# Where the gated weights are split into halves: a moved preparation in a linear-attention and two-feed-forward kernel

## The chip, the cores and the metric

One core of a Trainium2 chip runs the whole program. The metric is the device time of one execution in microseconds (us). The kernel before took 1247.94 us (median of 3 runs, 1246.14 to 1252.79). The engines are named as the profile names them: PE (TensorE matmul), DVE (VectorE), ACT (ScalarE), POOL (GpSimd) and SP (SyncE). "SPq" and "ACTq" are the DMA issues of SP and ACT.

## What is computed

Three stages follow each other, all in float32. First comes a recurrent attention with a decaying state, for 4 batches, 8 heads, 768 steps and head size 40:

```python
for t in range(S):
    y[:, :, t] = einsum('bhd,bhde->bhe', r_t, state)
    Sa = einsum('bhde,bhe->bhd', state, a_t)
    state = state * w_t - einsum('bhd,bhe->bhde', Sa, b_t) + einsum('bhd,bhe->bhde', v_t, k_t)
```

Its output, as 3072 tokens of width 320, goes through a gated feed-forward `(sigmoid(x @ w_gate) * (x @ w_val)) @ w_out` with hidden width 1536, and then through a second one, `h = x @ w_in; (h * sigmoid(1.702 h)) @ w_out2`, with hidden width 2048.

## The kernel before, in words

**Attention in slots.** The 768 steps are cut into 24 chunks of 32 steps. The engines walk in step over slots c = -8 to 24, each engine with its own hand-written order of operations. In slot c the recurrence of chunk c runs, the score matrices of chunk c+4 (`ca`) are made, and the decay products of chunk c+5 or c+6 (`turn_w`, `winv`) are made. A triangular inverse is solved for two chunks at once by `substitute`, 30 steps over two slots on POOL; for the first three pairs POOL makes 17 steps and DVE the last 13, so DVE has them in slots -1, 1 and 3.

**The queue of SP.** SP issues nearly all loads, in a fixed order. In slot c it issues 8 `winv` spreads (`spread_winv(c+5)`, which waits for DVE's reciprocal at the start of slot c), 4 loads of w, 8 of r, 8 of v, 4 of a and 8 of k and b: 40 DMAs. POOL's `scale_a` at the start of a slot waits for the a that SP loaded in the slot before, and POOL's substitution stands behind it.

**The gated feed-forward among the slots.** Its work is 72 units n: 6 token tiles of 512 tokens, each with 12 column blocks f of 128. Unit n is gate(n) (8 matmuls), val(n) (8) and, two units later, contract (8). Units 0 to 59 sit in slots 5 to 24, three a slot (`here(c, i)`); the last 12 come after the attention. PE runs gate, ACT the sigmoid, PE val, DVE the product h, ACT h_hi (`high`), DVE h_lo (`low`).

**The halves of the weights.** Products in float32 are made from a high and a low half of each operand. The halves of gate and value weights of one block lie in `gv` (768 KB), those of the output weights in `wo` (320 KB), each a ring of three buffers.

Before, a preparation makes all halves in slots -3 to 3, two blocks at a time: ACT loads the raw weights (`load_raw`, L679, seven DMAs) and makes the high halves (`prepare`, L668), DVE makes the low halves (`prepare`, L805), and SP stores both to `gv_t` and `wo_t` in DRAM (`keep`, L219, four DMAs a slot, the last of SP's slot). There is one raw buffer, `stage` with the first part of `x2_out`, so `load_raw` waits for DVE, and the second block of `prepare` waits for the store of the block three before it:

```python
        def prepare(g):
            act.wait_ge(raw_loaded, 16 * 7 * (g + 1))
            for i in range(2):
                f = 2 * g + i
                if f >= 3:
                    act.wait_ge(prep_stored[f % 3], 32 * (f // 3))
```

From slot 4 on SP loads the halves back from DRAM for every unit, also for the first tile: six loads in slot 4, then one of gv a unit and, from unit 2 on, one of wo a unit (`stream`). `stage` also holds the sigmoid and h of the feed-forward.

**SBUF.** `nat_kb` and `wex` are rings of KEPT = 8 chunks, `nat_w` is a ring of 3.

Of the kernel before, what the change touches and what calls it, by code (L numbers as in the profile page):

```python
# [4 lines left out]
def whole(nc, ctx, ps, r, k, v, w, a, b, w_gate, w_val, w_out, w_in2, w_out2, out, gv_t, wo_t, x2_t, x2_out, stage, x2_stored, moe):  # L5
# [20 lines left out]
    KEPT = LEAD + 4  # L26
# [10 lines left out]
    GV, VAL, WO = 4 * KT * T, 2 * KT * T, HD + REST + 2 * T  # L37
    PREP = -2
# [9 lines left out]
    nat_w = sb("nat_w", [T, 3, HD])  # L48
# [56 lines left out]
    raw_loaded, prep_hi, prep_lo = sem("raw_loaded"), sem("prep_hi"), sem("prep_lo")  # L105
    prep_stored = [sem(f"prep_stored{i}") for i in range(3)]
# [81 lines left out]
    def _(sp):  # L188
        def load_gv(n):
            if n < NT:  # L190
                if n < 3:
# [4 lines left out]

        def load_wo(n):
            if n < NT:
                if n < 3:
# [1067 lines left out]
```

## Time and profile before

| what | value |
|---|---|
| median of the runs | 1247.94 us |
| the profiled execution | 1248.56 us, span 1246.9 us |
| busy share of the span: PE, DVE, ACT, POOL | 87%, 47%, 35%, 40% |
| busy time of the DVE, ACT, POOL | 582.9, 437.7, 497.9 us |
| chain that ended last: PE, SPq, DVE | 72%, 9%, 7% |

All durations of the prediction come from the profiled execution, whose time lies 1.7 us over its span (what is ahead of the first and behind the last instruction) and 0.6 us over the median. A slot is found in the trace by ACT's copy `p_nat<-ps` (L708), once a slot, or by SP's first spread (L239). A row of the timeline gives start, duration, engine, line, operation, tiles and count, and in brackets how long the engine had been idle and on what.

### The profile page before, as it was taken

How to read it: one execution, taken by the hardware profiler on the slowest of the kernel's cores; microseconds unless marked ns; L12 is line 12 of the kernel's file. 1: busy time of each engine (PE TensorE's matmuls, PEld its weight loads, DVE VectorE, ACT ScalarE, POOL GpSimd, SP SyncE). 2: the span in 40 equal slices, each digit the busy share in tenths (PEclk: the TensorE clock that was granted, in tenths of full speed). 3: DMA queues.
4: the chain of work that ended last, by engine and by line, in shares of the span. 5: the costliest groups of instructions: out<-in, count | busy, mean ns of one | idle time of the engine just before them, and what ended most of it. 6: DMA issues, size and time to landing. Idle time of an engine off the chain costs nothing.

```text
span 1246.9 us, 39689 instructions
## 1 busy us (share of the span) xinstructions
PE 1078.8 (87%) x17160; PEld 903.9 (72%) x17160; DVE 582.9 (47%) x886; ACT 437.7 (35%) x726; POOL 497.9 (40%) x755
## 2 busy tenths in 40 slices
PE   2324454689999999999999999999999999999998
PEld 2314444567777777777777777777799999999997
DVE  6346565554546455655553442323344343434343
ACT  2423333333434343443444222224333333333332
POOL 3527262567576668575756820026211010101000
PEclk9998666799999999999999999999999999999999
DMA  6375654656567656666664445479411010100000
GB/s 126 61 218 121 157 148 119 213 109 176 146 157 189 160 156 160 182 166 161 157 170 138 139 137 155 145 226 321 138 35 34 15 47 0 46 0 21 0 21 21
DMA packets 213919, 152.49 MB, mean 122 GB/s; under 512 B 167552, under 2 KB 188032, under 8 KB 213760
## 3 DMA queue, kind: packets, MB, share of 16 engines
q1 hardware_dynamic: 201504, 142.65, 42.0%
q10 hardware_dynamic: 12256, 7.51, 2.2%
q8 instruction: 126, 2.06, 0.7%
q14 instruction: 33, 0.27, 0.1%
HBM read 120.98 MB, written 21.23 MB: 114 GB/s over the span
## 4 chain that ended last, share of the span: by engine, by line
PE 72%; SPq 9%; DVE 7%; issue 3%; POOL 3%; DMA 3%; ACT 2%; DVEq 0%; ACTq 0%; POOLq 0%
PE ps L424 6%; PE ps L1131 5%; PE ps L1130 5%; PE ps L1129 4%; PE ps L426 4%; PE ps L425 4%; PE ps L413 4%; PE ps L1149 4%; PE ps L1148 4%; PE ps L1150 3%; SPq L239 3%; PE ps L464 3%; PE ps L466 2%; PE ps L465 2%; PE ps L427 2%
## 5 line engine op out<-in xcount | busy, mean ns | idle before, releaser
L167 POOL TENSOR_TENSOR ws<-ws,tmp 128x84 f32<-128x84 f32 (+10 forms) x321 | 188.9, 588 | 25.1
L164 POOL TENSOR_TENSOR tmp<-ws 128x84 f32<-128x84 f32 (+10 forms) x321 | 179.0, 558 | 22.3
L424 PE MATMUL ps<-x_a,gv 128*128 128x512 f32 x288 | 125.9, 437 | 17.3 <-DVE stage L784 11.5
L967 POOL CAST x_a<-x_in 128x1536 f32 (+1 forms) x6 | 8.8, 1467 | 322.0 <-PE ps L1152 190.6
L1211 DVE TENSOR_TENSOR g<-sig,ps 128x512 f32<-128x512 f32 x96 | 66.1, 688 | 134.6 <-ACT sig L1190 134.6
L1131 PE MATMUL ps<-wo_hi,gv 128*128 128x320 f32 x384 | 118.7, 309 | 0.0
L1130 PE MATMUL ps<-wo_lo,gv 128*128 128x320 f32 x384 | 118.5, 309 | 0.0
L1129 PE MATMUL ps<-wo_hi,gv 128*128 128x320 f32 x384 | 118.2, 308 | 0.0
L426 PE MATMUL ps<-x_a,gv 128*128 128x512 f32 x288 | 114.1, 396 | 0.0
L425 PE MATMUL ps<-x_l,gv 128*128 128x512 f32 x288 | 113.6, 395 | 0.0
L1190 ACT ACTIVATE sig<-ps 128x512 f32<-128x512 f32 x96 | 57.6, 600 | 147.2 <-PE ps L1152 147.2
L654 ACT CAST h_hi<-stage 128x512 fp32r<-128x512 f32 x72 | 44.8, 622 | 163.8 <-DVE stage L784 163.4
L1199 DVE TENSOR_TENSOR gv<-g,gv 128x512 fp32r<-128x512 f32 x96 | 70.4, 734 | 66.1 <-ACT gv L1178 66.1
L784 DVE TENSOR_TENSOR stage<-stage,ps 128x512 f32<-128x512 f32 x72 | 49.5, 688 | 101.8 <-PE ps L428 86.9
L790 DVE TENSOR_TENSOR h_lo<-stage,h_hi 128x512 fp32r<-128x512 f32 x72 | 69.6, 967 | 48.0 <-ACT h_hi L654 48.0
L1178 ACT CAST gv<-g 128x512 fp32r<-128x512 f32 x96 | 59.7, 622 | 72.6 <-DVE g L1211 72.6
L424 PEld LDWEIGHTS ps<-x_a,gv 128*128 128x128 f32 x288 | 54.4, 189 | 32.5 <-issue 22.3
L355 POOL TENSOR_TENSOR nat_kb<-nat_kb,winv_kb 128x640 f32<-128x640 f32 x24 | 41.2, 1718 | 90.9 <-DMA winv_kb<-winv 90.9
L861 DVE SCALAR_TENSOR_TENSOR wide_vu<-ps,take_u,nat_v 128x320 f32<-128x320 f32 x48 | 24.2, 547 | 112.4 <-PE ps L516 112.4
L647 ACT ACTIVATE stage<-ps 128x512 f32<-128x512 f32 x72 | 43.1, 598 | 93.6 <-PE ps L428 93.6
L1149 PE MATMUL ps<-x_l,wi_hi 128*128 (+1 forms) x192 | 75.8, 395 | 0.0
L1148 PE MATMUL ps<-x_a,wi_hi 128*128 (+1 forms) x192 | 75.6, 394 | 0.0
(128 smaller groups left out, 2390.7 us busy)
## 6 DMA issues: line engine op xcount, KB each, us to landing
gv<-gv_t SPq DMA_DIRECT2D x72, 768.0 KB, 5.7
wo<-wo_t SPq DMA_DIRECT2D x72, 320.0 KB, 3.4
gv_t<-gv SPq DMA_DIRECT2D x12, 768.0 KB, 4.9
winv_kb<-winv SPq DMA_DIRECT2D x192, 40.0 KB
nat_w<-w_dram SPq DMA_DIRECT2D x96, 40.0 KB, 2.2
nat_v<-v_dram SPq DMA_DIRECT2D x192, 20.0 KB, 2.0
nat_r<-r_dram SPq DMA_DIRECT2D x192, 20.0 KB, 3.4
wo_t<-wo SPq DMA_DIRECT2D x12, 320.0 KB, 5.1
```

Source lines behind the costliest of these rows:

```text
L164: engine.tensor_tensor(tmp[:, 0:below, 0:j], ws[:, j + 1:C, j:j + 1].to_broadcast([T, below, j]), ws[:, j:j + 1, 0:j].to_broadcast([T, bel ...
L167: engine.tensor_tensor(ws[:, j + 1:C, 0:j], ws[:, j + 1:C, 0:j], tmp[:, 0:below, 0:j], ALU.add).then_inc(step, 1)
L424: mm(out, hi[:, cols], x_a[:, at0, m], start=m == 0, stop=False)
L425: mm(out, hi[:, cols], x_l[:, at0, m], start=False, stop=False)
L426: mm(out, lo[:, cols], x_a[:, at0, m], start=False, stop=False)
L790: vec.tensor_tensor(h_lo[:, n % 2], h, h_hi[:, n % 2].bitcast(F32), ALU.subtract).then_inc(lo_done, 1)
L1129: mm(acc, g_hi[:, f % HB, rows], wo_hi[:, f], start=(f == 0), stop=False)
L1130: mm(acc, g_hi[:, f % HB, rows], wo_lo[:, f], start=False, stop=False)
L1131: ins = mm(acc, g_lo[:, f % HB, rows], wo_hi[:, f], start=False, stop=(f == NF - 1))
L1148: mm(h, wi_hi[:, k, cols], xa[k], start=(k == 0), stop=False)
L1149: mm(h, wi_hi[:, k, cols], xl[k], start=False, stop=False)
L1199: nc.vector.tensor_tensor(g_lo[:, f % HB], g[:, f % 2], g_hi[:, f % HB].bitcast(F32), ALU.subtract).then_inc(s["lo_done"], 1)
```

## The change

The store to DRAM stays, since tiles 1 to 5 still load the halves, but the splitting moves. It is now done piece by piece in units n = -2 to 11 (`splits(c, i)`), that is from the second third of slot 4 to the end of slot 8. In unit n ACT and DVE split the gv of block n+2 and the wo of block n+1. PE's first tile reads `gv` and `wo` as they were split, and waits for `gv_lo` and `wo_lo` instead of for loads; the 12 gv and 12 wo loads of the first tile are gone. SP stores in unit n the gv of block n+1 and the wo of block n. The raw buffers are doubled; ACT issues the first two raw loads at the ends of slots 0 and 1, and the other four inside `split` in units 0, 2, 4 and 6 (slots 5, 5, 6 and 7), once DVE has made the low halves it needs. To make room, KEPT goes from 8 to 7, `nat_w` from 3 buffers to 2, and some tiles of the later stages share storage.

```diff
-    KEPT = LEAD + 4
+    KEPT = LEAD + 3
-    PREP = -2
+    FIRST = -2
-    nat_w = sb("nat_w", [T, 3, HD])
+    nat_w = sb("nat_w", [T, 2, HD])
+    def splits(c, i):
+        n = (c - BEGIN) * PER_SLOT + i
+        return n if FIRST <= n < NF else None
...
         def load_gv(n):
-            if n < NT:
+            if NF <= n < NT:
+                sp.wait_ge(val_done, n - 2)
+                if n < NF + 3:
+                    sp.wait_ge(gv_stored[n % 3], 16 * NF // 3)
...
+        def keep(n):
+            if n is None:
+                return
+            if 0 <= n + 1 < NF:
+                sp.wait_ge(gv_lo, n + 2)
+                sp.dma_start(gv_t[n + 1], gv[:, (n + 1) % 3].bitcast(F32)).then_inc(gv_stored[(n + 1) % 3], 16)
+            if n >= 0:
+                sp.wait_ge(wo_lo, n + 1)
+                sp.dma_start(wo_t[n], wo[:, n % 3].bitcast(F32)).then_inc(wo_stored[n % 3], 16)
         def stream(c, i):
+            keep(splits(c, i))
             n = here(c, i)
...
         def load_w(n):
-                upto(sp, w_turned, n - 2)
+                upto(sp, w_turned, n - 1)
...
-        keep(0)
         load_w(5)
...
-        keep(1)
         load_a(sp, 5)
         for c in range(NC + 1):
-            if c == BEGIN - 1:
-                for n in range(3):
-                    load_gv(n)
-                    load_wo(n)
-            if c - PREP < NF // 2:
-                keep(c - PREP)
...
         def gate(n):
-            pe.wait_ge(ld_gv[n % 3], 16 * (n // 3 + 1))
+            if n < NF:
+                pe.wait_ge(gv_lo, n + 1)
+            else:
+                pe.wait_ge(ld_gv[n % 3], 16 * ((n - NF) // 3 + 1))
...
+        def split(n):
+            f = n + 2
+            if f < NF:
+                g = f // 2
+                act.wait_ge(raw_gv[g % 2], 16 * 6 * (g // 2 + 1))
+                if f >= 3:
+                    act.wait_ge(val_done, f - 2)
+                    act.wait_ge(gv_stored[f % 3], 16 * (f // 3))
+                for m in range(2):
+                    ins = copy(hi, raw_tile(g, m)[:, :, f % 2 * T:(f % 2 + 1) * T])
+                ins.then_inc(gv_hi, 1)
+            f = n + 1
+            if 0 <= f < NF:
+                act.wait_ge(raw_wo[g % 2], 16 * (g // 2 + 1))
+                if f >= 3:
+                    act.wait_ge(con_done, f - 2)
+                    act.wait_ge(wo_stored[f % 3], 16 * (f // 3))
+                copy(wo[:, f % 3, HI12:], raw_o[:, g % 2, f % 2, 0:2 * T])
+                copy(wo[:, f % 3, HI3:HI12], raw_o[:, g % 2, f % 2, 2 * T:]).then_inc(wo_hi, 1)
+            if n >= 0 and n % 2 == 0:
+                load_raw(n // 2 + 2)
         def load_raw(g):
-            upto_all(act, prep_lo, 2 * g)
+            if g >= NF // 2:
+                return
+            if g >= 2:
+                act.wait_ge(gv_lo, 2 * (g - 2) + 2)
+                act.wait_ge(wo_lo, 2 * (g - 2) + 2)
...
             high(here(c, 0))
+            split(splits(c, 0))
             sigmoid(here(c, 1))
...
-            if 1 <= c + 1 - PREP < NF // 2:
-                load_raw(c + 1 - PREP)
             high(here(c, 1))
+            split(splits(c, 1))
             sigmoid(here(c, 2))
...
-            if 0 <= c + 1 - PREP < NF // 2:
-                prepare(c + 1 - PREP)
+            split(splits(c, 2))
+            if 0 <= c < 2:
+                load_raw(c)
```

The last `split` above is ACT's. DVE's waits for `gv_hi` and `wo_hi` and makes the low halves of the same blocks by two subtractions for gv and two for wo. It is called on DVE here:

```diff
             low(here(c - 1, 2))
+            split(splits(c - 1, 2))
...
             low(here(c, 0))
+            split(splits(c, 0))
...
-            if 0 <= c - PREP < NF // 2:
-                prepare(c - PREP)
...
             low(here(c, 1))
+            split(splits(c, 1))
```

## Rows read from the trace of the kernel before

**Rows 1.** The page's slices: granted clock of PE in 40 equal slices.
```profile
PEclk9998666799999999999999999999999999999999
```

**Rows 2.** Windows: length, busy us of PE, PEld, DVE, ACT, POOL; clock; DMA share; GB/s.
```profile
341.20:370.60 29.40, 29.25 (x636) 23.34 (x637) 15.24 (x22) 11.75 (x19) 21.04 (x35) 1.00 0.61 161
275.00:285.00 10.00, 9.46 (x88) 7.07 (x88) 3.15 (x3) 2.34 (x4) 4.87 (x12) 0.50 0.93 224
```

**Rows 3.** Timeline of ACT: the copy that marks slot 0, and slot 6.
```profile
102.74 0.42 ACT L708 COPY p_nat<-ps 128x320 f32<-128x320 f32 x1
...
280.20 0.43 ACT L708 COPY p_nat<-ps 128x320 f32<-128x320 f32 x1 [0.27 <-PE ps L499]
```

**Rows 4.** The chain that ended last, from 55 to 330 us, by line.
```profile
by line: SPq L239 7.4%; issue 7.0%; SPq L255 6.9%; SPq L246 6.2%; DVE ws L167 5.3%; DVE xt L164 5.2%; PE ps L413 4.1%; SPq L230 3.5%; POOL ws L167 3.2%; POOL tmp L164 2.9%; DMA wo_t<-wo 2.8%; PE ps L424 2.6%; SPq L184 2.5%; SPq L178 2.4%; D
```

**Rows 5.** Timeline of SP's DMA issues, ahead of slot 0 and in slots 0, 4, 5.
```profile
72.82 0.58 SPq L223 DMA_DIRECT2D gv_t<-gv  x1
...
76.12 3.56 SPq L230 DMA_DIRECT2D nat_w<-w_dram  x4
...
101.56 4.95 SPq L239 DMA_DIRECT2D winv_kb<-winv  x8
...
119.55 1.91 SPq L178 DMA_DIRECT2D nat_a<-a_dram  x4
...
126.20 0.44 SPq L223 DMA_DIRECT2D gv_t<-gv  x1
...
225.19 5.66 SPq L239 DMA_DIRECT2D winv_kb<-winv  x8
...
246.42 3.09 SPq L178 DMA_DIRECT2D nat_a<-a_dram  x4
...
254.58 5.49 SPq L239 DMA_DIRECT2D winv_kb<-winv  x8
...
262.23 0.45 SPq L195 DMA_DIRECT2D gv<-gv_t  x1
...
278.77 1.44 SPq L203 DMA_DIRECT2D wo<-wo_t  x1
```

**Rows 6.** ACT's high halves by line: their time, and what ACT waited for ahead of them.
```profile
L676 ACT CAST gv<-stage x24: 507/508/514, 41.6 to 192.9; 128x384 fp32r<-128x384 f32 x24
...
  DMA wo_t<-wo: 27.1, 4
```

**Rows 7.** Timeline of POOL: first and last operation of slot 5.
```profile
251.24 0.87 POOL L349 TENSOR_TENSOR nat_a<-nat_a,wex 128x320 f32<-128x320 f32 x1 [5.70 <-DMA nat_a<-a_dram]
...
272.55 0.25 POOL L167 TENSOR_TENSOR ws<-ws,tmp 128x30 f32<-128x30 f32 x1
```

**Rows 8.** Timeline of PE: the first matmul of gate(3), at the start of slot 6.
```profile
275.54 0.77 PE L424 MATMUL ps<-x_a,gv 128*128 128x512 f32 x1 [5.39 <-DVE stage L784]
```

**Rows 9.** Timeline of DVE: the reciprocal that opens slot 4.
```profile
223.02 2.14 DVE L853 RECIPROCAL winv<-winc 128x320 f32<-128x320 f32 x1
```

**Rows 10.** Timeline of ACT's DMA issues: first and last of the seven of load_raw(3).
```profile
114.20 0.37 ACTq L685 DMA_DIRECT2D stage<-moe_w_gate_dram  x1
...
117.61 0.60 ACTq L688 DMA_DIRECT2D x_out<-moe_w_out_dram  x1
```

**Rows 11.** By line: two of these seven issues, four of the low halves (min/median/max ns).
```profile
L687 ACTq DMA_DIRECT2D stage<-moe_w_gate_dram x12: 497/612/2726, 9.3 to 174.0; - x12
L812 DVE TENSOR_TENSOR gv<-stage,gv x24: 536/551/1025, 57.7 to 204.3; 128x384 fp32r<-128x384 f32 x24
```

**Rows 12.** Timeline of slot 8, ACT: the second and third sigmoid.
```profile
351.17 0.60 ACT L647 ACTIVATE stage<-ps 128x512 f32<-128x512 f32 x1 [1.24 <-PE ps L428]
...
361.41 0.60 ACT L647 ACTIVATE stage<-ps 128x512 f32<-128x512 f32 x1 [0.84 <-PE ps L428]
```

**Rows 13.** Timeline of slot 8, PE: the first matmul of the second and third val.
```profile
356.15 0.50 PE L424 MATMUL ps<-x_a,gv 128*128 128x512 f32 x1
...
364.79 0.50 PE L424 MATMUL ps<-x_a,gv 128*128 128x512 f32 x1
```

More of the change, by code:

```diff
@@ L36, in whole @@
     LAG = 2
[L37 to L38 removed]
+    VAL, HI3, HI12 = 2 * KT * T, HD, HD + REST
+    FIRST = -2
     buffers = ExitStack()
@@ L86, in whole @@
     EXPAND, ACC = 4, (5, 6, 7)
-    ld_w = [sem(f"ld_w{i}") for i in range(3)]
+    ld_w = [sem(f"ld_w{i}") for i in range(2)]
     ld_a = [sem(f"ld_a{i}") for i in range(3)]
@@ L104, in whole @@
     x_hi, x_lo = sem("x_hi"), sem("x_lo")
-    raw_loaded, prep_hi, prep_lo = sem("raw_loaded"), sem("prep_hi"), sem("prep_lo")
-    prep_stored = [sem(f"prep_stored{i}") for i in range(3)]
+    raw_gv, raw_wo = [sem(f"raw_gv{i}") for i in range(2)], [sem(f"raw_wo{i}") for i in range(2)]
+    gv_hi, gv_lo, wo_hi, wo_lo = (sem(n) for n in ("gv_hi", "gv_lo", "wo_hi", "wo_lo"))
+    gv_stored, wo_stored = [sem(f"gv_stored{i}") for i in range(3)], [sem(f"wo_stored{i}") for i in range(3)]
     ld_gv, ld_wo = [sem(f"ld_gv{i}") for i in range(3)], [sem(f"ld_wo{i}") for i in range(3)]
@@ L466, in contract @@
                 mm(ps[:, ACC[m]], hi, h_lo[:, n % 2], **last)
-            both = weights[:, 2 * T:HD + REST]
+            both = weights[:, 2 * T:HI12]
             mm(ps[:, ACC[2]], both, h_hi[:, n % 2], **st)
@@ L820, in turn_w @@
                 upto(dve, scanned, n)
-                vec.transpose(w_turn[:, :, 1:], blocks(nat_w[:, n % 3])).then_inc(w_turned, 1)
+                vec.transpose(w_turn[:, :, 1:], blocks(nat_w[:, n % 2])).then_inc(w_turned, 1)
                 dve.wait_ge(w_turned, n + 1)
@@ L1034, in second @@
     wo_hi, wo_lo = (sb(f"wo2_{x}", [P, NF, DM], F32R) for x in ("hi", "lo"))
-    raw_i, raw_o = sb("raw_i2", [P, 2, KT * FG * P]), sb("raw_o2", [P, 2, FG, DM])
+    raw_i = sb("raw_i2", [P, 2, KT * FG * P])
+    raw_o = moe["spare"][:, 0:2 * FG * DM].rearrange("p (b f c) -> p b f c", b=2, f=FG)
     x_in, x_a, x_l = sb("x2_in", [P, KT, TT]), sb("x2_a", [P, 2 * KT, TT], F32R), sb("x2_l", [P, 2 * 2, TT], F32R)
-    sig, g, o_nat = sb("sig2", [P, 2, TT]), sb("g2", [P, 2, TT]), sb("o_nat", [P, NJ, DM])
+    sig, g, o_nat = moe["pair"], sb("g2", [P, 2, TT]), sb("o_nat", [P, NJ, DM])
     over = moe["gv"].rearrange("p a b -> p (a b)")[:, 0:2 * HB * TT].rearrange("p (x h t) -> p x h t", x=2, h=HB)
@@ L1236, in build @@
         x2_out = sb("x2_out", [P, KT, TT])
-        stage = sb("stage", [P, 2, KT * FG * P])
+        stage = sb("stage", [P, 2, 2, KT * FG * P])
         moe = dict(x_a=sb("x_a", [P, 2, KT, TT], F32R), x_l=sb("x_l", [P, 2, 2, TT], F32R), gv=sb("gv", [P, 3, 4 * KT * P], F32R),
                    wo=sb("wo", [P, 3, H * D + (H * D - 2 * P) + 2 * P], F32R), h_hi=sb("h_hi", [P, 2, TT], F32R),
-                   h_lo=sb("h_lo", [P, 2, TT], F32R), rest=sb("rest", [H * D - 2 * P, TT]))
-        moe = {n: t[:] for n, t in moe.items()}
+                   h_lo=sb("h_lo", [P, 2, TT], F32R), rest=stage[0:H * D - 2 * P, 0, 0, 0:TT],
+                   spare=stage[:, 1].rearrange("p a b -> p (a b)"), pair=sb("pair", [P, 2, TT]))
+        moe = {n: t if n in ("rest", "spare") else t[:] for n, t in moe.items()}
         ps = ctx.enter_context(nc.psum_tensor("ps", [P, 8, TT], F32))
```

83 lines of the change are left out of this document (38 added, 45 removed).

## The prediction

> **What bounds the kernel now.** I read the page's slices first, then the windows, then the chain of the early slots, and last the timelines of the engines in it. The slices of the granted clock show where PE is not the bound: the 4th to 8th slice, that is from about 100 to 250 us, lie at 6 to 8 tenths, and all from the 9th on at 9 or more [rows 1]. A window over slot 8 shows PE busy for 29.25 of 29.4 us at full clock [rows 2]. From slot 6 to the end PE is the bound and its work does not change. So the change can win only ahead of gate(3), at 275.54 us [rows 8], and lose only by holes that it makes in PE's row behind that.
>
> Slots 0 to 5 take 280.20 - 102.74 = 177.5 us, 29.6 each [rows 3], with little for PE to do. The chain of waits from 55 to 330 us names SP's issues of winv, v, r and w (L239, L255, L246, L230), DVE's substitution (L167, L164) and, at 2.8%, the landing of the store of wo [rows 4]. SP's own timeline says why: from the first spread of slot 0 (101.56) to its first store (126.20) it issues 40 DMAs in 24.6 us without a pause [rows 5]. Behind them stand the four stores of the preparation, and behind their landing stands ACT: 27.1 us in 4 waits of its high halves went to the store of wo [rows 6]. So a slot is SP's pass plus a piece of the preparation. In slot 5 the end comes from POOL: it starts when the last nat_a has landed (251.24, issued from 246.42), and ends its substitution at 272.80 [rows 5, 7]. DVE's transpose of the inverse and its product follow, and PE begins gate(3) after 5.39 us of idleness [rows 8].
>
> **What it removes, step by step.**
>
> 1. Ahead of slot 0. The stores of the first two blocks stand in SP's queue right ahead of the load of w for the next `turn_w`: 76.12 - 72.82 = 3.3 us [rows 5]. They go. The next four stores go too, but behind them SP then waits for DVE's reciprocal anyway. Gain 3.3: the first spread of slot 0 moves from 101.56 to 98.3.
>
> 2. Slots 0 to 3. Before, SP needs 225.19 - 101.56 = 123.6 us for four passes [rows 5]. Without stores and without ACT's waits for them a pass is bare issue. Bounds: 24.6 us in slot 0, with raw loads beside it, and in slot 5 278.77 - 254.58 = 24.2 less the two gv loads in it (one at 262.23, its like some 10 us later, about 0.5 each), 23.2 us [rows 5]. I take 24.0, since slots 0 and 1 still have a raw load each. Four passes are 96 us. Gain 27.6, and 25.2 to 30.8 from the bounds. The other links of the ring have room: DVE's reciprocal of the next slot must be done when SP ends its pass, and the compute part of a slot without preparation is some 15 to 20 us, but DVE's substitution in slots 1 and 3 has to start after POOL's. That is the place where this step may fail.
>
> 3. Slot 4. Before, nat_a is issued 246.42 - 225.19 = 21.2 us after the spread, six loads of halves among them; in slot 0 it is 119.55 - 101.56 = 18.0 [rows 5]. The new slot 4 has one store at its end. Gain 3.2. POOL's slot 5 then begins at 251.24 - (3.3 + 27.6 + 3.2) = 217.1, and ends 21.6 us later at 238.7.
>
> 4. The other way into slot 6. From the reciprocal that opens slot 4 (223.02) to PE's last matmul ahead of its idle time (275.54 - 5.39 = 270.15) it is 47.1 us [rows 8, 9]. If SP is the bound of slot 4, that reciprocal starts no later than 192, so PE is done by 239 at the latest, and ACT's new work in slot 5 (step 6) adds up to 5. That is level with POOL's 238.7. I charge 1 us. Gate(3) moves from 275.54 to 242.4. Gain so far 33.1.
>
> 5. The shorter rings. `load_w` and `load_kb` wait for one chunk later than before. Both stand behind the wait for the reciprocal of slot c, which DVE runs after the transpose and the y of slot c-1 that they need. Cost 0; if that order did not hold, SP would stop in each slot. The 24 removed loads lie in DMA time and in SP's spare time; slots 5 to 8 get as many stores. Cost and gain 0.
>
> **What it adds.**
>
> 6. Raw loads in ACT's order. Seven issues took 117.61 + 0.60 - 114.20 = 4.0 us [rows 10], and single ones of them up to 2.7 instead of 0.6 [rows 11]. Unit 0 and unit 2 have theirs in slot 5, where PE waits for POOL anyway; unit 2's delays `p_nat` of slot 6, but PE has then 10 us of work at half clock [rows 2] ahead of it. Units 4 and 6 lie in the stretch bound by PE. There ACT has its high halves to make (gv 2 x 0.51 [rows 6]; wo has 320 columns against 768, by the same rate 0.5 in all: 1.5), waits for DVE's low halves (about 1.5 more), and then issues for 4.0. In slot 8's times the idle 0.84 ahead of the third sigmoid means that ACT was free at 360.57 [rows 12]; the sigmoid would end at 360.57 + 1.5 + 1.5 + 4.0 + 0.6 = 368.2 against val at 364.79 [rows 13]: PE stands 3.4 us in slot 6. For unit 6 in slot 7 it is 349.93 + 1.5 + 2.0 + 4.0 + 0.6 = 358.0 against 356.15 [rows 12, 13]: 1.9 us. Sum 5.3. A jam of the queue such as the 2.7 us would add 2 to 4 to each; I take 6.5, from 4 to 13.
>
> 7. The halves themselves. In each of 12 units ACT gets 1.5 us and DVE four subtractions, 2 x 0.55 for gv [rows 11] and by the same rate 0.5 for wo, 1.6 in all. ACT is idle 1.24 or 0.84 ahead of its sigmoid [rows 12] and the sigmoid ends 4.4 and 2.8 us ahead of val [rows 12, 13], so ACT's part is hidden by PE's gate and scores. DVE is busy 15.2 of 29.4 us [rows 2]; 4.9 more fit, but they stand in front of `lkt` and `svu`, which PE awaits. Bounds: 0, and 12 x 1.6 = 19 if every one of them counted. I take 2, near the lower end, as the waits of both that I can place end before PE comes to them.
>
> A rule speaks against this step. The subtractions were 0.54 us at best and 1.03 at worst [rows 11], and POOL is busy in 21.0 of 29.4 us of slot 8 [rows 2]. The Trainium skill (SBUF — State Buffer, section "SBUF: two separate sides") says that an operation of VectorE with two inputs in SBUF and one of GpSimd that reads SBUF lock a port pair against each other for a whole instruction. The spread of the row agrees. By it the 48 subtractions would come at about 1.0 us instead of 0.55.
>
> 8. The clock. PE's idle 5.4 us are followed by 10 us at a granted clock of 0.50, the level of 1.2 GHz, from 275 to 285 [rows 2, 8], which costs 5 us. I expect the same once more: no change. If PE comes to slot 6 without a pause, 5 us are won; if the holes of step 6 make such a stretch each, up to 10 are lost. The Trainium skill (TensorE: Matmul & The Clock Gate, section "Part 1: The HAM clock gate") says that the half rate is the default and that activity releases it, which is what these rows show; it would speak for the loss.
>
> **The sum.** 1248.6 - 3.3 - 27.6 - 3.2 + 1.0 + 6.5 + 2.0 = 1224.0 us. It is made against the profiled execution; the median of the runs lies 0.6 lower, too little to matter. 0.5%, some 6 us, is about what a measurement of this kernel can tell from no change.
>
> **The rivals.**
>
> A, the forecast: SP's bare pass bounds slots 0 to 4. 1224, own range 1217 to 1232. Chance 0.58.
>
> B, the solve bounds instead: POOL's first part of a pair starts only when the nat_a of the slot before has landed, and DVE's 13 steps and PE's scores follow, so that slots 0 to 3 average about 27 us. For it: the substitution has 10.5% of the chain [rows 4]. Against: it waited for SP's loads at its start. Then step 2 gains 15.6 and the time is 1236. Chance 0.16.
>
> C, it wins more: passes of 23.2 us (3 more), no half clock (5), raw loads half hidden (3). 1213. Chance 0.10.
>
> D, slower: a ring of three between SP, ACT and PE. ACT may write block f only when the store of block f-3 has landed, and that store stands in SP's queue behind up to 16 loads of r and v; by step 4 SP enters slot 5 well behind DVE. If SP keeps that lag through slots 5 to 8, each of the 9 blocks from f=3 on waits, ACT holds its sigmoid, and PE stands. It decides from 24.6 / 9 = 2.7 us a block; at 4 us a block it is 1224 + 36 = 1260. Against: stores of unit n-2 are issued at least a third of a slot earlier, and SP's pass of 28 us is shorter than PE's 29.4. Chance 0.07.
>
> E, no change in effect: the early slots are bound by something that I read as slack, for instance POOL, so that the time stays within a few us: 1247. Chance 0.05.
>
> F, the port rule: each of the 48 subtractions costs its 1.0 us minus 0.55 more, holds up POOL's operations as long, and stands in PE's way in full: 48 x 0.45 = 22 more. 1246. Chance 0.04.
>
> **How the numbers follow.** Faster by over 0.5% (under 1241.7) are A, B and C and a third of E and F: 0.87. The rest of E and F is within 0.5%: 0.06. Slower is D: 0.07. The range takes in A, B and C with their bounds and leaves out D, E and F: 1210 to 1241.
>
> **What would show it.** Right: SP's spreads in slots 0 to 4 follow each other at 23 to 25 us with no pause; `p_nat` of slot 6 near 246 instead of 280.20; PE's row with a hole of 2 to 4 us each in slots 6 and 7 ahead of a val, ended by ACT's sigmoid, and slots of 29.4 us from 8 on. Wrong in step 2: pauses in SP's row ahead of L239, ended by DVE's reciprocal. Wrong in step 6 or 7: more or longer holes on PE in slots 5 to 8, with a wait for DVE's subtraction or a store behind them. Wrong in step 8: half clock in other stretches than one at the start of slot 6.

## The result, and the profile after

| what | before | after |
|---|---|---|
| median of the runs | 1248.70 us (1246.14 to 1252.79, 5 runs) | 1238.81 us (1237.06 to 1242.03, 5 runs) |
| ratio, 95% interval | 1 | 0.9921 (0.9894 to 0.9948) |
| span of the profiled execution | 1246.9 us | 1236.1 us |

The change makes the kernel 0.8% faster, 10 us where 24 were forecast. The direction was right and the range from 1210 to 1241 holds the time, but the gain is less than half of what the sum gave. By the number alone this would be rival B, with its 1236; by the passes of SP below, 24.8 us against B's 27, it is not. I look first at where the two traces part. A slot is again marked by ACT's copy `p_nat`, now L734: slots 0, 5, 6, 8 and 9 of the kernel after, from ACT's timeline.

```profile
81.50 0.43 ACT L734 COPY p_nat<-ps 128x320 f32<-128x320 f32 x1
...
213.01 0.43 ACT L734 COPY p_nat<-ps 128x320 f32<-128x320 f32 x1
...
253.02 0.42 ACT L734 COPY p_nat<-ps 128x320 f32<-128x320 f32 x1
...
326.07 0.42 ACT L734 COPY p_nat<-ps 128x320 f32<-128x320 f32 x1
...
355.37 0.42 ACT L734 COPY p_nat<-ps 128x320 f32<-128x320 f32 x1
```

In [rows 3] slot 6 begins at 280.20; here it does at 253.02, 27 us earlier. At slot 8, which began at 341.2 [rows 2], the lead is 15.1 us, and at the end of the span 10.8. So there are three accounts: what the slots ahead of gate(3) win, what slots 5 to 7 give back, and what is lost later.

**Ahead of gate(3).** SP's timeline after has the first spread of slots 0 and 4, and PE's timeline the first matmul of gate(3), which is [rows 8] after the change.

```profile
97.19 1.78 SPq L250 DMA_DIRECT2D winv_kb<-winv  x3
...
196.51 3.80 SPq L250 DMA_DIRECT2D winv_kb<-winv  x6
```

```profile
244.90 0.47 PE L427 MATMUL ps<-x_a,gv 128*128 128x512 f32 x1
```

Four passes took 196.51 - 97.19 = 99.3 us, 24.8 each, where [rows 5] had 123.6 and the forecast 96. Gate(3) moved from 275.54 to 244.90: 30.6 us won of the 33.1 forecast. This part is nearly what was expected. SP issues from 97.19 to 221.82 without a pause, the sign that the forecast had named for its step 2. At the start of slot 2 its row, and DVE's reciprocal that the spread waits for, are:

```profile
146.76 0.46 SPq L194 DMA_DIRECT2D nat_kb<-b_dram  x1
147.31 5.95 SPq L250 DMA_DIRECT2D winv_kb<-winv  x8
```

```profile
142.91 2.15 DVE L888 RECIPROCAL winv<-winc 128x320 f32<-128x320 f32 x1
```

The reciprocal ended at 145.06, 2.2 us before the spread began. So SP's queue sets these passes, but with little room to the next path. The chain of waits from 95 to 200 us, by line, runs along that path:

```profile
by line: issue 16.8%; PE ps L416 16.0%; DVE xt L173 10.7%; DVE ws L176 8.2%; PE ps L525 6.2%; PE ps L567 6.2%; PE ps L516 6.1%; ACT lc L770 4.9%; ACT vut L749 4.7%; ACT kbt L743 2.9%; PE ps L499 2.6%; PE ps L632 2.5%; PE ps L555 2.2%; PE ps
```

The lines of SP, first in [rows 4], are gone from the front, and DVE's substitution (L173, L176) has 18.9%. Single executions differ here: in the traces of the seven kernels below that leave the first slots alone (experiments 1, 2, 3, the first kernel of 8, and 9 but for its second), a pass took 24.9 to 26.5 us.

**Behind gate(3).** Windows over slots 5 to 9, and over three stretches right behind holes of PE, with the columns of [rows 2]:

```profile
213.01:253.02 40.01, 33.34 (x635) 26.05 (x635) 24.37 (x36) 15.07 (x31) 29.27 (x52) 0.83 0.64 170
253.02:289.49 36.47, 30.22 (x620) 23.45 (x621) 20.29 (x30) 15.48 (x32) 22.13 (x29) 0.86 0.69 203
289.49:326.07 36.58, 33.33 (x636) 26.11 (x637) 24.12 (x37) 15.15 (x31) 18.60 (x36) 0.86 0.54 150
326.07:355.37 29.30, 29.15 (x636) 23.23 (x637) 20.98 (x30) 13.49 (x25) 16.06 (x23) 1.00 0.55 167
355.37:386.22 30.85, 29.27 (x636) 23.33 (x637) 17.54 (x26) 12.86 (x22) 19.64 (x33) 1.00 0.69 177
253.50:263.00 9.50, 9.50 (x208) 7.73 (x209) 4.20 (x6) 4.53 (x9) 3.31 (x4) 0.82 0.63 203
282.01:286.60 4.59, 4.59 (x72) 3.25 (x72) 0.69 (x1) 0.61 (x2) 3.00 (x5) 0.57 1.09 291
307.52:317.40 9.88, 9.88 (x144) 7.38 (x144) 5.96 (x11) 6.79 (x15) 2.85 (x10) 0.54 0.63 182
```

Slots 6 and 7 take 36.5 us each; before they took 31.6 and 29.4. From gate(3) to `p_nat` of slot 8 it is 326.07 - 244.90 = 81.2 us against 341.2 - 275.54 = 65.7: 15.5 us given back. PE's timeline shows the places; these are all its pauses of over 1 us between 240 and 380 us.

```profile
253.50 1.12 PE L525 MATMUL ps<-p_nat,xt 32*32 32x40 f32 x64 [3.09 <-ACT p_nat L734]
...
276.84 0.79 PE L632 MATMUL ps<-nat_kb,svu 64*32 64x40 f32 x64 [1.19 <-DVE svu L934]
...
282.01 0.80 PE L427 MATMUL ps<-x_a,gv 128*128 128x512 f32 x1 [4.38 <-ACT pair L654]
...
307.52 0.79 PE L427 MATMUL ps<-x_a,gv 128*128 128x512 f32 x1 [3.10 <-ACT pair L654]
```

Together 11.8 us. ACT's timeline shows what is behind them: first the seven issues of unit 2 ahead of `p_nat` of slot 6, then all of unit 4, that is the high halves, 3.2 us of waiting for DVE's low halves, the seven issues in 5.0 us, and only then the sigmoid (`pair`, L654).

```profile
247.86 0.38 ACTq L712 DMA_DIRECT2D stage<-moe_w_gate_dram  x1
...
251.82 0.60 ACTq L715 DMA_DIRECT2D x_out<-moe_w_out_dram  x1
...
271.71 0.92 ACT L688 CAST gv<-stage 128x384 fp32r<-128x384 f32 x2
...
272.85 0.24 ACT L698 CAST wo<-x_out 128x64 fp32r<-128x64 f32 x1
276.27 0.38 ACTq L712 DMA_DIRECT2D stage<-moe_w_gate_dram  x1
...
278.52 2.10 ACTq L714 DMA_DIRECT2D stage<-moe_w_val_dram  x2
280.65 0.61 ACTq L715 DMA_DIRECT2D x_out<-moe_w_out_dram  x1
281.36 0.60 ACT L654 ACTIVATE pair<-ps 128x512 f32<-128x512 f32 x1 [8.28 <-issue]
```

The rest of the account is the clock. It reads 0.82, 0.57 and 0.54 right behind the holes, the last two close to the lower level of 1.2 GHz. A stretch in which PE is busy loses (1 - clock) of its length: 1.7, 2.0 and 4.5 us, 8.2 in all, against 9.46 x 0.50 = 4.7 in the stretch of [rows 2]. (What the clock loses inside a hole, as while PE stands ahead of 282.01, costs nothing more.) So the clock costs 3.5 us more than before, and 11.8 + 3.5 = 15.3 is nearly all of the 15.5. The Trainium skill (TensorE: Matmul & The Clock Gate, section "Part 1: The HAM clock gate") says that the half rate is the default and that activity releases it; by that rule each hole can cost more than its own length, and these windows agree.

There is no wait left at gate(3): PE comes to it at 244.90 without a pause and at full clock. One reason stands in slot 5. The seven issues of unit 0 hold ACT from 224.01 to 228.54, the sigmoid comes behind them, and PE waits for it; behind that, PE's row runs at half clock.

```profile
224.01 0.41 ACTq L712 DMA_DIRECT2D stage<-moe_w_gate_dram  x1
...
228.64 0.60 ACT L654 ACTIVATE pair<-ps 128x512 f32<-128x512 f32 x1 [7.63 <-issue]
```

```profile
229.29 0.79 PE L427 MATMUL ps<-x_a,gv 128*128 128x512 f32 x1 [2.32 <-ACT pair L654]
```

```profile
229.29:235.00 5.71, 5.71 (x73) 4.41 (x73) 1.93 (x4) 5.58 (x11) 4.38 (x7) 0.50 0.96 301
```

**Later.** From slot 9 to the end another 4.3 us go: 1.2 in slot 9, 1.3 in slot 11 and 1.7 in slot 22. Slot 9 has a hole that had none before: DVE waits for POOL's solve, and PE's row waits for DVE's product. DVE's timeline, and PE's:

```profile
380.71 1.25 DVE L951 STREAM_TRANSPOSE xt<-ws 128x1024 f32<-128x1024 f32 x1 [2.34 <-POOLq L383]
```

```profile
383.38 0.47 PE L427 MATMUL ps<-x_a,gv 128*128 128x512 f32 x1 [1.21 <-DVE pair L811]
```

Slot 11 has one more of 1.4 us. Slot 22 has no new hole; its clock reads 0.94, where it was 1.00. The windows, after and before:

```profile
736.75:766.36 29.61, 27.89 (x544) 21.79 (x545) 8.62 (x15) 6.75 (x12) 0.00 (x0) 0.94 0.49 151
```

```profile
749.42:777.37 27.95, 26.45 (x544) 20.75 (x545) 8.63 (x15) 6.77 (x11) 0.00 (x0) 1.00 0.51 158
```

No run ties this third part to the change. The three accounts, 30.6 - 15.5 - 4.3, give the 10.8 us of the spans.

### The profile page after: what moved, and what is told of

It reads as the page before. It is cut to its first block, busy times and chain, and to the rows that moved or that the text cites. A ratio compares the mean times of both kernels' runs of the same rounds, so it can differ in the third digit from the quotient of the medians.

```text
span 1236.1 us, 39702 instructions
## 1 busy us (share of the span) xinstructions
PE 1086.4 (88%) x17160; PEld 909.0 (74%) x17160; DVE 586.6 (47%) x886; ACT 436.8 (35%) x738; POOL 492.1 (40%) x755
## 4 chain that ended last, share of the span: by engine, by line
PE 74%; DVE 6%; SPq 4%; issue 4%; POOL 4%; ACT 3%; DMA 2%; ACTq 2%; DVEq 0%; POOLq 0%
PE ps L427 6%; PE ps L416 5%; PE ps L429 5%; PE ps L1167 5%; PE ps L1166 5%; PE ps L428 5%; PE ps L1165 5%; PE ps L1185 4%; PE ps L1184 4%; PE ps L1186 4%; PE ps L473 3%; PE ps L430 2%; PE ps L431 2%; PE ps L474 2%; PE ps L475 2%
## 5 line engine op out<-in xcount | busy, mean ns | idle before, releaser
L176 POOL TENSOR_TENSOR ws<-ws,tmp 128x84 f32<-128x84 f32 (+10 forms) x321 | 190.4, 593 | 25.2
L173 POOL TENSOR_TENSOR tmp<-ws 128x84 f32<-128x84 f32 (+10 forms) x321 | 176.1, 549 | 22.3
L427 PE MATMUL ps<-x_a,gv 128*128 128x512 f32 x288 | 128.0, 444 | 22.9 <-ACT pair L654 12.9
L1247 DVE TENSOR_TENSOR g<-pair,ps 128x512 f32<-128x512 f32 x96 | 66.0, 687 | 134.7 <-ACT pair L1226 134.7
L429 PE MATMUL ps<-x_a,gv 128*128 128x512 f32 x288 | 116.5, 404 | 0.0
L428 PE MATMUL ps<-x_l,gv 128*128 128x512 f32 x288 | 116.2, 403 | 0.0
L1226 ACT ACTIVATE pair<-ps 128x512 f32<-128x512 f32 x96 | 57.5, 599 | 147.5 <-PE ps L1188 147.5
L661 ACT CAST h_hi<-pair 128x512 fp32r<-128x512 f32 x72 | 44.7, 621 | 168.3 <-DVE pair L811 167.8
L811 DVE TENSOR_TENSOR pair<-pair,ps 128x512 f32<-128x512 f32 x72 | 49.5, 688 | 110.5 <-PE ps L431 102.1
L817 DVE TENSOR_TENSOR h_lo<-pair,h_hi 128x512 fp32r<-128x512 f32 x72 | 60.6, 842 | 46.3 <-ACT h_hi L661 46.3
L654 ACT ACTIVATE pair<-ps 128x512 f32<-128x512 f32 x72 | 43.0, 597 | 111.6 <-PE ps L431 82.3
L358 POOL TENSOR_TENSOR nat_kb<-nat_kb,winv_kb 128x640 f32<-128x640 f32 x24 | 37.6, 1568 | 99.7 <-DMA winv_kb<-winv 99.7
L1165 PEld LDWEIGHTS ps<-wo_hi,gv 128*128 128x128 f32 x384 | 72.1, 188 | 3.7
```

The costliest lines, as they stand in the source:

```text
L173: engine.tensor_tensor(tmp[:, 0:below, 0:j], ws[:, j + 1:C, j:j + 1].to_broadcast([T, below, j]), ws[:, j:j + 1, 0:j].to_broadcast([T, bel ...
L176: engine.tensor_tensor(ws[:, j + 1:C, 0:j], ws[:, j + 1:C, 0:j], tmp[:, 0:below, 0:j], ALU.add).then_inc(step, 1)
L427: mm(out, hi[:, cols], x_a[:, at0, m], start=m == 0, stop=False)
L428: mm(out, hi[:, cols], x_l[:, at0, m], start=False, stop=False)
L429: mm(out, lo[:, cols], x_a[:, at0, m], start=False, stop=False)
L1165: mm(acc, g_hi[:, f % HB, rows], wo_hi[:, f], start=(f == 0), stop=False)
```

## The experiments

All ratios are against the kernel before, timed on the same chip; the kernel after stands at 1238.8 us.

**1. The raw loads, later in ACT's order.** The seven issues leave `split` and stand behind the next sigmoid.

```diff
-            if n >= 0 and n % 2 == 0:
+        def refill(n):
+            if n is not None and n >= 0 and n % 2 == 0:
                 load_raw(n // 2 + 2)
...
+            refill(splits(c - 1, 2))
             if real(ca):
                 act.wait_ge(pe_at, ca + 1)
...
             sigmoid(here(c, 1))
+            refill(splits(c, 0))
...
                 widen(ca + 1)
+            refill(splits(c, 1))
             high(here(c, 2))
```

> The changed kernel with its four later raw loads moved in ACT's order from the end of split to places where ACT need not wait for DVE: behind the next sigmoid (units 0, 6), behind the widening of kb (unit 4), behind the copy of the turned state in the next slot (unit 2). Nothing else differs. Theory 1 (the holes on PE in slots 5 to 7 come from ACT's stand between high and sigmoid, that is from the wait for the low halves plus seven issues): the holes of 3.1, 4.4 and 3.1 us ahead of u, val and val vanish, one or two half-clock stretches go with them; from gate(3) to the copy p_nat of slot 8 it takes 68 to 71 us instead of 81, and the time is 1224 to 1230. Theory 2 (the splitting itself, on DVE's port and in front of the score masks, holds up PE): the stretch stays at 78 us or more and the time at 1235 or more.

Measured: 1235.29 us (1231.63 to 1236.73), ratio 0.990 (0.9872 to 0.9929). The early slots, which the edit does not touch, were slower in this profile (26.5 us a pass, gate(3) at 250.2), so I compare from gate(3) on. The 4.4 us hole at the sigmoid is gone, and from gate(3) to slot 8 it is 73.8 us instead of 81.2. But a hole of 1.8 us came where ACT's copy `rt` now stands behind the issues, one of 2.1 in slot 6 and one of 0.9 at `svu`, and slot 9 grew from 30.8 to 34.3 us. Half of what slots 5 to 7 won was lost again there. Stretch and time both lie above the 68 to 71 us and the 1224 to 1230 that I expected.

**2. No raw loads, and 3. hardly any halves.** The second kernel drops `load_raw(2)` to `(5)`, the third also cuts the copies and subtractions of blocks 3 to 11 to four columns.

```diff
         def load_raw(g):
-            if g >= NF // 2:
+            if g >= 2:
                 return
...
+                    cols = T if f < 3 else 4
+                    ins = copy(hi[:, :, 0:cols], raw_tile(g, m)[:, :, f % 2 * T:f % 2 * T + cols])
```

> The changed kernel without the raw loads of blocks 4 to 11; the halves of these blocks are made from the raw weights of blocks 0 to 3, so this part of the computation is left out, while all copies, subtractions and stores of halves stay. Theory 1 (raw loads in ACT's order are the cost): gate(3) to p_nat of slot 8 takes 67 to 70 us, time 1222 to 1228. Theory 2 (the halves are the cost): 78 us or more, time 1235 or more.

> As the run without raw loads of blocks 4 to 11, and in addition the copies and subtractions of blocks 3 to 11 touch only 4 columns of each piece: their work is left out, their order and semaphores stay. The difference to the run without raw loads is the price of making the halves. Theory 1: 1 to 3 us, since ACT and DVE have it in their idle time. Theory 2 (port and masks): 8 us or more.

Measured: 1229.78 us (1226.24 to 1232.62), ratio 0.9856 (0.9828 to 0.9883), and 1227.50 us (1226.40 to 1232.55), ratio 0.9857 (0.9825 to 0.9889). The raw loads cost 9 us of the kernel's time; 1229.78 is a little over the expected 1222 to 1228. The second kernel makes the halves of blocks 4 to 11 from the raw weights of blocks 0 to 3, so only the loads are missing. The difference for the halves themselves is 2.3 us by the medians and nothing by the ratios, which is under what these runs can tell. In the second kernel gate(3) to slot 8 is 64.8 us, as short as before the change, though all halves are still made there. Its windows over slot 6 and slot 9:

```profile
253.16:283.58 30.42, 29.22 (x636) 23.22 (x637) 19.76 (x34) 15.49 (x32) 20.19 (x32) 1.00 0.54 155
...
343.03:382.86 39.83, 32.17 (x636) 25.23 (x637) 18.31 (x26) 12.89 (x22) 20.64 (x36) 0.91 0.71 187
```

Slot 6 is at full clock without raw loads, so the extra half clock of the kernel after came from the holes. What is left of it stands where it did before the change, behind a wait at gate(3). That wait is back in the kernels whose raw loads are moved or left out while SP still loads a: it is 3.79 us in experiment 1, and here are the first matmuls of gate(3) in experiment 2 and in the third kernel of experiment 9.

```profile
248.94 0.77 PE L427 MATMUL ps<-x_a,gv 128*128 128x512 f32 x1 [5.65 <-DVE pair L811]
```

```profile
246.09 0.77 PE L430 MATMUL ps<-x_a,gv 128*128 128x512 f32 x1 [4.43 <-DVE pair L818]
```

Slot 9 takes 39.8 us: a new wait, larger than the one it followed. PE's timeline of the same kernel in slot 9:

```profile
353.85 0.50 PE L427 MATMUL ps<-x_a,gv 128*128 128x512 f32 x1 [3.04 <-DMA gv<-gv_t]
...
378.67 0.76 PE L427 MATMUL ps<-x_a,gv 128*128 128x512 f32 x1 [4.28 <-DVE pair L811]
```

Both come from SP: the product waits for POOL's solve, and POOL, idle for 11.2 us, started when the last a had landed at 354.7. SP's timeline has the spreads of slots 8 and 9 and the loads of gv block 13 and of a:

```profile
321.42 7.06 SPq L250 DMA_DIRECT2D winv_kb<-winv  x8
...
345.46 0.86 SPq L203 DMA_DIRECT2D gv<-gv_t  x1
346.37 3.72 SPq L187 DMA_DIRECT2D nat_a<-a_dram  x4
...
356.28 1.15 SPq L250 DMA_DIRECT2D winv_kb<-winv  x2
```

This pass takes 34.9 us against a slot of 29.3, since slot 8 has the last stores and already the first loads of halves.

**4. Four more DMAs on SP.** In slots 0 to 3 the load of w is followed by four copies of w to a spare place in DRAM.

```diff
+                if 7 <= n < 11:
+                    for i in range(B):
+                        sp.dma_start(moe["spare_t"][4 * (n - 7) + i], steps_of(w, i, n)).then_inc(more, 16)
```

> The changed kernel with 4 more DMAs in SP's queue in each of slots 0 to 3, right behind the loads of w: they copy the same steps of w to a spare DRAM tensor that nobody reads. Theory 1 (SP's bare pass bounds slots 0 to 4): each pass grows by 2 to 2.5 us, the first spread of slot 4 comes 8 to 10 us later (205 instead of 196.5), gate(3) 8 to 10 us later (253 to 255) and the time is 1247 to 1249. Theory 2 (POOL's solve or the compute part bounds these slots): gate(3) moves by under 3 us and the time by under 3 us.

Measured: 1249.66 us (1242.65 to 1253.65), ratio 1.001 (0.9989 to 1.0031). Four passes took 114.7 us, 15.3 more than in the kernel after, where I had expected 8 to 10, and the whole took 10.8 us more. So SP's queue binds when it gets longer. Slot 9 is 35.7 us here, so not all of the 10.8 need come from the first slots.

**5. The kernel before with the shorter rings.** KEPT 7 and two buffers of `nat_w`, nothing else.

```diff
-    KEPT = LEAD + 4
+    KEPT = LEAD + 3
-    nat_w = sb("nat_w", [T, 3, HD])
+    nat_w = sb("nat_w", [T, 2, HD])
-                upto(sp, w_turned, n - 2)
+                upto(sp, w_turned, n - 1)
```

> The kernel before with the shorter rings alone (KEPT 7, nat_w 2, and their waits one chunk later). By step 5 of the prediction the time does not change: 1246 to 1251. Rival: SP stops in each slot for the buffer that comes free later, and the time grows by 5 us or more.

Measured: 1248.58 us (1244.58 to 1251.22), ratio 0.9992 (0.9976 to 1.0007). The rings are free, as forecast.

**6. Loads of a by ACT in slots 0 to 3.** The reverse of the fourth: SP's pass has four issues fewer.

```diff
             if real(n):
-                load_a(sp, n)
+                if c > 3:
+                    load_a(sp, n)
...
+            if 0 <= c <= 3:
+                load_a(act, c + LEAD + 2)
```

> The changed kernel with the four loads of a in slots 0 to 3 issued by ACT, behind its copy of kbt, instead of by SP. SP's pass there has 36 DMAs instead of 40, and a is issued some 5 us after the start of the slot instead of 18. Theory 1 (SP's pass bounds these slots): passes of 22.5 to 23.5 us, the first spread of slot 4 at 186 to 191 instead of 196.5, p_nat of slot 5 some 6 to 9 us earlier, and the time 1230 to 1234. Theory 2 (the bound is next door, POOL's solve or the compute part): p_nat of slot 5 under 3 us earlier, the time 1236 or more.

Measured: 1238.56 us (1237.26 to 1242.31), ratio 0.9921 (0.9894 to 0.9949): no gain. The passes were 23.0, 27.9, 23.7 and 25.1 us. SP's timeline shows its last load of slot 1 and the first spread of slot 2, and DVE's timeline what this waits for:

```profile
142.38 0.45 SPq L194 DMA_DIRECT2D nat_kb<-b_dram  x1
148.32 1.78 SPq L250 DMA_DIRECT2D winv_kb<-winv  x3
```

```profile
132.09 1.25 DVE L942 STREAM_TRANSPOSE ws<-lc 128x1024 f32<-128x1024 f32 x1 [1.09 <-ACT lc L773]
...
144.38 1.25 DVE L954 STREAM_TRANSPOSE xt<-ws 128x1024 f32<-128x1024 f32 x1
...
146.15 2.15 DVE L891 RECIPROCAL winv<-winc 128x320 f32<-128x320 f32 x1
```

SP is done at 142.8 and stands until the reciprocal ends at 148.3. DVE made its 13 steps of the substitution from 133 to 144 ahead of it. Part of this is the edit's own doing: the four issues take ACT 3.38 us in slot 1, `lc` comes later, and the reciprocal ends 3.2 us later than in the kernel after (145.06). But there, too, it had only 2.2 us of room. So SP's queue sets the passes of the kernel after, and shortening it gives nothing, since DVE's path lies level with it within 2 us. The expected gain of 5 to 9 us is refuted, and the prediction's rival B is half right.

**7. DVE's 13 steps shortened,** in the kernel of experiment 6 and in the kernel after.

```diff
-            below = C - 1 - j
+            below = 1 if short else C - 1 - j
```

> Leaves out most of DVE's part of the inverse for the first three pairs: its 26 operations stand and wait as before, but each updates one row in place of 1 to 13. a is issued by ACT in slots 0 to 3 as in the kernel at 1238.6 us, whose passes were 23.0, 27.9, 23.7 and 25.1 us. Theory B (in every other slot DVE's substitution of 12 us, ahead of its reciprocal, holds the spread, so with SP's pass shortened the slots gain nothing): the passes of slots 1 and 3 fall to 23 to 24, gate(3) comes 4 to 6 us earlier, time 1233 to 1235. Theory A (SP's queue and the landing of its loads alone set the slots): passes as they were, time 1238.

> Leaves out the same part of the inverse on DVE, SP's queue as in the kernel after. Theory A with B level behind it: SP's passes of 24 to 25 us are the bound here, DVE's reciprocal ends 2 to 5 us before the spread that waits for it, so the gain is 0 to 2 us: 1237 to 1239. Theory B as the only bound: the passes of slots 1 and 3 fall below 24 and the time to 1234.

Measured: 1226.68 us (1224.44 to 1230.36), ratio 0.9834 (0.9804 to 0.9864), and 1233.22 us (1230.79 to 1239.13), ratio 0.9874 (0.9849 to 0.9898). With both loads taken off, the passes are 22.7, 23.6, 22.7 and 24.0 us. The gain over experiment 6 is 12 us, over twice the expectation. Some of that is the first spread of slot 0, which comes 5.7 us earlier: DVE has such a piece in slot -1 too, which I had left out. With SP's queue as it was, the same cut gains 5.6 us by the medians, more than the 0 to 2 that I expected. Its profiled execution, at 1239.13 the slowest of the four, does not show where: the first spread of slot 0 comes 5.4 us earlier, but the four passes take 104.0 us, with no pause on SP, and the spread of slot 4 is only 0.8 earlier. So ahead of slot 0 DVE's substitution is the bound, and in slots 0 to 3 one has to shorten both SP's pass and DVE's work to win; the source of the 5.6 is open.

**8. The late raw loads, and a ahead of v in SP's order;** then the same with a on ACT in slots 0 to 3.

```diff
             load_r(c + 1)
+            if real(c + LEAD + 2):
+                load_a(sp, c + LEAD + 2)
             load_v(c + 2)
```

> The run with the later raw loads, and in addition SP issues the loads of a ahead of those of v in every slot. Theory 1 (what is left of the loss comes from slot 9, where POOL gets nat_a late because SP's pass of slot 8 holds both the last stores and the first loads of halves): a comes 4 to 5 us earlier, the hole of 3.3 us at the end of slot 9 vanishes, and the time is 3 to 6 us under that of the run with late raw loads alone, 1229 to 1232. Theory 2 (slot 9 is late for another reason, or v is now late instead): the hole or one like it stays, 1234 or more.

> All three together: raw loads later in ACT's order, a ahead of v on SP, and the loads of a of slots 0 to 3 on ACT. If the three causes are the ones named (SP's pass in slots 0 to 4, ACT's stand for the raw loads in slots 5 to 7, POOL's late start in slot 9), the gains add up: 1221 to 1227. If early gains are swallowed by slot 5, where PE, ACT and POOL end within a few us of each other, 1229 or more.

Measured: 1231.85 us (1229.29 to 1232.96), ratio 0.9853 (0.9829 to 0.9878), and 1233.73 us (1227.76 to 1235.93), ratio 0.988 (0.9855 to 0.9905). The first is at the upper end of what I expected, but its hole stayed; the second missed 1221 to 1227. Slot 9 is still 33.3 and 36.8 us, with PE standing for gv block 13. An early slot 8 is not all that makes slot 9 long: it is 34.2, 35.2 and 35.7 us in experiment 6, the second kernel of 7 and experiment 4, with slot 8 at 325.1, 320.0 and 333.9. The 30.9 of the kernel after, with slot 8 at 326.1, is the shortest of them. All are single executions.

**9. Slot 8's queue,** four times: on each of the two kernels of experiment 8, on the kernel without raw loads, and alone. In slot 8 ACT issues the loads of a, k and b, and SP issues the stores and the load of block 13 ahead of v.

```diff
+            if c == 8:
+                stream(c, 1)
             load_v(c + 2)
-            stream(c, 1)
+            if c != 8:
+                stream(c, 1)
-            if real(n):
+            if c != 8 and real(n):
...
+            if c == 8:
+                load_a(act, c + LEAD + 2)
             high(here(c, 0))
...
             sigmoid(here(c, 2))
+            if c == 8:
+                load_kb(act, c + LEAD + 2)
```

> The late raw loads and a ahead of v, as in the kernel that ran at 1231.9 us, and slot 8 relieved on SP: in slot 8 alone ACT issues the 4 loads of a and the 8 of k and b (of the slot after next), and SP issues the stores and the load of gv block 13 ahead of v. Theory 1 (SP's pass of slot 8, the last with stores and the first with loads of halves, is 35 us against a slot of 29.3, so its loads of gv and a are late in slot 9; that is the 4 us of slot 9): SP's pass of slot 8 falls to under 30 us, slot 9 to 29.3 to 30.5 us without a hole of PE at gv or at pair, and the time by 3 to 5 us to 1227 to 1229. Theory 2 (the loads land late because the DMA queues carry stores, raw loads and halves at once, whoever issues them and when): slot 9 stays at 33 us and the time at 1232.

> The same relief of slot 8 on top of a issued by ACT in slots 0 to 3 too. Theory 1: slot 9 at 29.3 to 30.5 us; the early slots as in the kernel with a on ACT, so 1226 to 1229. Theory 2: 1232 to 1234.

> Leaves out the raw loads of blocks 4 to 11, so those weights are of other blocks, as in the kernel that ran at 1229.8 us; and in slot 8 alone ACT issues the loads of a, k and b, and SP issues gv block 13 ahead of v. Theory 1 (with the raw loads gone the slots 5 to 8 come out as forecast, but slot 9 gave 10 us of it back, 39.8 us in place of 29.3, since SP's pass of slot 8 is the longer one by then): slot 9 falls to 29.3 to 31 us and the time to 1220 to 1223, under the 1224 of the forecast less its 6.5 us for the raw loads' holes and more than the 1217.5 of that sum by what the early slots missed. Theory 2 (slot 9 is long for the DMA load of that stretch): time 1228 to 1231.

> The kernel after with only slot 8's queue changed in the same way (a, k and b from ACT, gv block 13 ahead of v). Here slots 6 and 7 come late by the raw loads' holes, so SP's pass of slot 8 has caught up by slot 9, whose loss was 1.5 us, with 1.3 more in slot 11. Theory 1: those 2 to 4 us come back, time 1235 to 1237. Theory 2: no change, 1238 to 1239.

| kernel | us | ratio | slot 9 without and with, us |
|---|---|---|---|
| late raw loads, a ahead of v | 1227.84 (1225.83 to 1234.63) | 0.9832 (0.9805 to 0.9859) | 33.3, 30.2 |
| the same, a on ACT early | 1230.03 (1219.75 to 1231.70) | 0.9836 (0.9782 to 0.9889) | 36.8, 30.2 |
| no raw loads | 1220.66 (1220.13 to 1225.63) | 0.9791 (0.9763 to 0.9820) | 39.8, 30.3 |
| the kernel after | 1236.64 (1232.50 to 1237.81) | 0.9898 (0.9872 to 0.9924) | 30.9, 29.7 |

Slot 9 in the first and in the third, from their windows:

```profile
356.52:386.72 30.20, 29.48 (x636) 23.41 (x637) 17.74 (x26) 12.84 (x21) 20.26 (x40) 1.00 0.53 141
```

```profile
341.58:371.83 30.25, 29.52 (x636) 23.45 (x637) 17.72 (x26) 12.82 (x21) 18.95 (x33) 1.00 0.68 179
```

In the third, the DMA share of slot 9 is 0.68, hardly below the 0.71 of the 39.8 us slot, and the slot is whole. It was SP's queue, what it held and in what order, not the traffic of slot 9. Its SP pass of slot 8 fell from 34.9 to 28.5 us. The table leaves out a part of the price: with the edit slot 8 itself takes 31.3, 31.2, 29.8 and 30.6 us, where it took 29.3 without. In the kernel after the move gives 2.2 us; the two intervals overlap, and slots 8 and 9 together are as long in both traces (60.3 and 60.2 us), so this gain is not shown. The first and the third came out as expected; the second lies 1 us above its 1226 to 1229. The first two kernels keep all of the work and beat both the kernel before and the kernel after; their order between themselves is open.

## Why the forecast was off

The forecast gained 24.6 us against the profiled execution and the traces show 10.8. Of the 13.8 between them:

- **Steps 1 to 4: 2.5 us.** Right in mechanism up to the spread of slot 4. Gate(3) came at 244.90 instead of 242.4: the first spread of slot 0 was 1.1 us earlier than forecast (97.19 against 98.3), the four passes 3.3 longer (24.8 us each instead of 24.0), the rest 0.3 longer. The place named in step 2, DVE's substitution, did not fail in this kernel but lies level with SP within some 2 us (experiments 4, 6, 7). Rival B had put the period at 27 us. Step 4 had put PE's own way into gate(3) level with POOL's, and so it was; steps 6 and 8 still counted on PE's wait there.
- **Step 5: 0.** Right (experiment 5).
- **Step 6: mis-sized, 3.3 us with step 7.** Forecast 3.4, 1.9 and nothing for unit 2, 6.5 with the allowance. Measured 4.38, 3.10 and 3.09, with 1.19 more at `svu`: 11.8. The failed statement is that unit 2's issues delay `p_nat` of slot 6 while PE "has then 10 us of work at half clock". That half-clock stretch was there because PE had stood 5.39 us for POOL [rows 2, 8]. In the kernel after PE came to gate(3) with no wait and had 5.5 us of work at full clock, to 250.40; the issues of 247.86 to 252.42 then stood in its way. It was not the shorter early slots alone that took the wait away: in the six kernels of experiments 1, 2, 3, 8 and 9 that move or drop the raw loads and leave a on SP in slots 0 to 3, PE again stands 1.5 to 7.1 us at gate(3). In those that keep the loads inside `split` (the kernel after, experiment 4, the second of 7, the last of 9) it is 0 to 1.9. Step 6 had hidden unit 0 and unit 2 under the same wait, and unit 0 with its half clock used it up. In unit 4 the wait for the low halves was 3.2 us, not 1.5.
- **Step 7: 0 to 2 us.** Right at 2, as far as the runs can tell. Cutting the work to four columns won 2.3 us by the medians (experiment 3), and rival F, which priced it at 22, is refuted. Steps 6 and 7 together are 11.8 us against 8.5, so 3.3 over.
- **Step 8: the step that failed, 3.5 us.** Forecast 5 us once more, no change. Measured 8.2 us while PE was busy, behind three holes instead of one wait, within the 10 that the step named for that case but did not charge. Experiment 2 ties it to the holes: slot 6 at full clock when they are gone. Steps 6 and 8 have to be read together. From gate(3) to PE's first product behind `p_nat` it is 253.50 - 244.90 = 8.6 us, and before the change it was 285.11 - 275.54 = 9.6: unit 2's hole only took the place of the old half clock. What came on top is the half clock behind the holes. The row of before that ends the 9.6 us is:

```profile
285.11 1.12 PE L516 MATMUL ps<-p_nat,xt 32*32 32x40 f32 x64
```

- **Missing from the sum: 4.3 us,** of which slots 9 and 11 are 2.5. Stores and loads of halves meet in SP's pass of slot 8, and in slot 9 POOL starts late, since it waits for a. "Slots of 29.4 us from 8 on" was wrong for slots 9 and 11. This is rival D's place, SP's queue, with another mechanism: POOL and, in experiments 2 and 8, PE waited for loads issued late. Nothing in the forecast priced it. The other 1.7 us are the clock of slot 22, whose cause is open.

On step 7 the kernel after by line shows the low halves of gv longer than in [rows 11], where the median was 551 ns (min/median/max ns):

```profile
L842 DVE TENSOR_TENSOR gv<-stage,gv x24: 545/733/1885, 204.0 to 336.0; 128x384 fp32r<-128x384 f32 x24
```

The Trainium skill's rule of the port pair (SBUF — State Buffer, section "SBUF: two separate sides") agrees with these durations, though no run here takes POOL's part away. By experiment 3 the longer operations lay in time that PE did not wait for.

The account: 2.5 + 3.3 + 3.5 + 4.3 = 13.6 of the 13.8; 0.2 is left by rounding and small gaps. The check of this account is the third kernel of experiment 9, with the raw loads gone and slot 8 in order: gate(3) at 246.09, `p_nat` of slot 8 at 311.78, 65.7 us apart as before the change. The forecast without its 6.5 for the raw loads is 1217.5; with gate(3) 3.7 later than forecast it is 1221.2, 2 for step 7 among them, and 1220.7 was measured. That it fits to half a microsecond is partly luck: the 2 us of step 7 were not spent by slot 8, and 2 others went behind it. But the early gain was real, and most of the loss lay in the raw loads, the clock that they cost, and, once the raw loads are gone, slot 8's queue.

## What to carry over

When an edit is costed at nothing because something else keeps the engine waiting, check that the wait is still there in the changed kernel, and that no other hidden edit has already used it. Charge a hole of PE with the clock behind it. When a change makes a stage arrive 30 us earlier, look at the queue passes of the next stages as well, above all at the one where two kinds of traffic change over: it can be longer than the slot. A resource that binds when it is loaded more need not give anything back when it is relieved; try both directions before calling it the bound.

## What the runs showed of the hardware

- A hole of PE can cost more than twice its length. Behind the one of 3.10 us at 307.52 the granted clock was 0.54 for 9.88 us, 4.5 us lost. It need not: the hole of 1.21 us in slot 9 brought none (that slot reads 1.00), and behind the wait of 5.65 us at gate(3) in experiment 2 the clock was 0.64 for the 4.2 us to `p_nat`, 1.5 lost, and 1.00 in slot 6.
- Issues of one kind on a DMA queue do not always take the same time. The eight spreads of one slot took 4.95 us in [rows 5] and 7.06 in slot 8 of experiment 2, and two issues of raw loads 2.10 us at 278.52 against 1.16 at 250.63. Dense transfers do not explain it: the DMA share was 0.53 during the 7.06 us, and 0.97 from 391.89 to 397.00 in the kernel after, when the eight took 5.09.
- Four added DMAs a slot took 2.6 us to issue in slot 0 of experiment 4. Its passes were 28.7 us, 2.2 to 3.9 above the 24.8 to 26.5 of the kernels that leave the first slots alone.
